# Attention scores from 64-row matmuls, two heads beside each other in the array

**Trace summary.** One profiled execution on the slowest core, in us unless ns is written; L12 is line 12 of the kernel. 1 busy time (PEld: TensorE's weight loads), 2 busy tenths in 40 slices (PEclk: granted clock), 3 DMA queues, 4 the chain that ended last, 5 costly groups with the idle time before them and its releaser, 6 DMA issues.

```text
span 979.0 us, 16260 instructions
## 1 busy us (share of the span) xinstructions
PE 932.9 (95%) x5380; PEld 843.7 (86%) x5381; DVE 500.6 (51%) x1094; ACT 297.6 (30%) x601; POOL 301.5 (31%) x260
## 2 busy tenths in 40 slices
PE   6999999995999999999977999999999999999998
PEld 6999999994888888989866899899899889889888
DVE  7598989886354564554324631631532541551450
ACT  2233333331223232322223423322422422422421
POOL 5376666661073674386732100100010010000000
PEclk9799999995999999999988999999999999999999
DMA  7353353323573675377622000000010010000000
GB/s 296 116 191 125 134 188 129 129 94 113 226 277 103 222 273 192 124 276 276 209 68 62 25 17 24 11 29 24 0 40 24 0 40 24 0 0 32 0 0 32
DMA packets 42146, 101.44 MB, mean 104 GB/s; under 512 B 4552, under 2 KB 24304, under 8 KB 42128
## 3 DMA queue, kind: packets, MB, share of 16 engines
q0 software_dynamic: 19408, 56.83, 16.6%
q1 hardware_dynamic: 18256, 38.29, 11.6%
q10 hardware_dynamic: 4464, 6.10, 1.8%
HBM read 83.31 MB, written 17.89 MB: 103 GB/s over the span
## 4 chain that ended last, share of the span: by engine, by line
PE 81%; DVE 12%; issue 3%; DMA 1%; ACT 1%; DVEq 1%; SPq 0%; POOL 0%; ACTq 0%; POOLq 0%
PE bank L958 19%; PE bank L960 19%; PE bank L959 19%; PE bank L1085 12%; PE bank L1092 3%; DVE RT L694 2%; PE bank L1025 2%; DVE As L760 2%; DVE base L745 2%; PE bank L1051 1%; PE bank L1067 1%; PE bank L1133 1%; DVE St L793 1%; DVE St L784 1%; PE bank L1046 1%
## 5 line engine op out<-in xcount | busy, mean ns | idle before, releaser
L958 PE MATMUL bank<-XFH,GU_high 128*128 128x512 f32 x432 | 168.9, 391 | 1.2 <-DVE XFL L920 1.2
L960 PE MATMUL bank<-XFH,GU_low 128*128 128x512 f32 x432 | 168.8, 391 | 0.0
L959 PE MATMUL bank<-XFL,GU_high 128*128 128x512 f32 x432 | 168.8, 391 | 0.0
L936 DVE TENSOR_TENSOR tt<-bank,hf 128x512 f32<-128x512 f32 x72 | 49.8, 691 | 142.0 <-ACT hf L630 142.0
L515 POOL DMA_INDIRECT YG<-y_sorted,yslot_u x24 | 23.2, 967 | 253.9 <-DVE Yn L913 248.1
L958 PE MATMUL bank<-WOH,HTH 128*128 128x384 f32 x288 | 98.6, 342 | 0.0
L958 PEld LDWEIGHTS bank<-XFH,GU_high 128*128 128x128 f32 x432 | 81.5, 189 | 18.4 <-DVE XFL L920 1.6
L960 PE MATMUL bank<-WOH,HTL 128*128 128x384 f32 x288 | 96.7, 336 | 0.0
L959 PE MATMUL bank<-WOL,HTH 128*128 128x384 f32 x288 | 96.4, 335 | 0.0
L960 PEld LDWEIGHTS bank<-XFH,GU_low 128*128 128x128 f32 x432 | 81.4, 188 | 17.0
L959 PEld LDWEIGHTS bank<-XFL,GU_high 128*128 128x128 f32 x432 | 81.5, 189 | 16.7
(11 more groups left out here) (197 smaller groups left out, 1896.0 us busy)
## 6 DMA issues: line engine op xcount, KB each, us to landing
tok<-in_rkv SPq DMA_DIRECT2D x26, 576.0 KB, 3.8
W_raw<-in_moe_w POOLq DMA_DIRECT2D x12, 768.0 KB, 11.4
W_high<-in_moe_w POOLq DMA_DIRECT2D x12, 768.0 KB, 13.0
Rt<-in_r_t SPq DMA_DIRECT2D x26, 256.0 KB, 3.9
W_raw<-in_moe_w POOLq DMA_DIRECT2D x6, 1024.0 KB, 6.5
W_high<-in_moe_w POOLq DMA_DIRECT2D x6, 1024.0 KB, 8.8
xr<-x_sorted SPq DMA_DIRECT2D x28, 192.0 KB, 3.6
y_sorted<-y_out ACTq DMA_DIRECT2D x27, 192.0 KB, 1.9
```

The costliest lines, as they stand in the source:

```text
L936: dve.tensor_tensor(tt[:, :], bank[f % 2][:, :], hf[:, f % 2, :], ALU.mult)\
L958: pe.matmul(dst, lh, rh, start=first, stop=False)
L959: pe.matmul(dst, lh, rl, start=False, stop=False)
L960: return pe.matmul(dst, ll, rh, start=False, stop=last)
```

**Starting point.**

| what | before |
|---|---|
| time, median of 3 | 980.74 us |
| the profiled execution's own span | 979.0 us |
| TensorE matmul busy in the span | 932.9 us (95%) |
| VectorE busy | 500.6 us (51%) |
| ScalarE busy | 297.6 us (30%) |
| GpSimd busy | 301.5 us (31%) |
| scores (L1025), TensorE busy | 56.2 us, 384 instructions |
| key copies (L544), ScalarE busy | 28.9 us, 50 instructions |

**Computes.**

```python
state = np.zeros((B, H, D, D), dtype=np.float32)
for t in range(S):
    kt, vt, rt = (k[:, :, t], v[:, :, t], r[:, :, t])
    cur = np.einsum('bhd,bhe->bhde', u[None] * kt, vt)
    y[:, :, t] = np.einsum('bhd,bhde->bhe', rt, state + cur)
    state = w[None, :, :, None] * state + np.einsum('bhd,bhe->bhde', kt, vt)
...
x = np.ascontiguousarray(attn_out.transpose(0, 2, 1, 3)).reshape(B * S, H * D)
x = _moe_ref(x=x, **moe_kwargs)
return _moe2_ref(x=x, **moe2_kwargs)
```

**Change tried.** The transposed keys are copied in one instruction, with no zeros beside them, into `KT`. Each head's score matmul takes the 64 rows of its half of the partitions, and the two halves write to two banks: bank 2 has the even heads, bank 3 the odd heads, so `As` is in that order and the products read it so. Both banks are complete with the last pair. The state part of the first pair goes ahead of the wait for the second mask, and the state product of the first pair comes behind it. An expert's number also gets bounds where TensorE reads it.

```diff
-            ("RT", [P, 2, PAIRS, P], F32), ("KTz", [P, PAIRS, 2, P], F32),
+            ("RT", [P, 2, PAIRS, P], F32), ("KT", [P, PAIRS, P], F32),
...
-            constant(pool.memset(KTz[:, :, :, :], 0.0))
+            constant(pool.memset(KT[:, :, :], 0.0))
...
-            def k_beside_zeros(n):
+            def k_columns(n):
                 act.wait_ge(s_tr, n)
-                for hh in range(2):
-                    rows = slice(hh * HS, (hh + 1) * HS)
-                    ins = act.copy(KTz[rows, :, hh, :], cut(bank[0], PAIRS, P)[rows, :, :])
-                ins.then_inc(s_kt, 1)
+                act.copy(KT[:, :, :], cut(bank[0], PAIRS, P)).then_inc(s_kt, 1)
...
-                        for h in range(H):
-                            q = h // 2
-                            mm = pe.matmul(bank[2 + h // 4][:, h % 4 * P:(h % 4 + 1) * P],
-                                           KTz[:, q, h % 2, :], RT[:, i, q, :], start=True, stop=True)
-                            if h % 4 == 3:
-                                mm.then_inc(s_a, 1)
+                        for q in range(PAIRS):
+                            for hh in range(2):
+                                half = slice(hh * HS, (hh + 1) * HS)
+                                mm = pe.matmul(bank[2 + hh][:, q * P:(q + 1) * P], KT[half, q, :],
+                                               RT[half, i, q, :], start=True, stop=True)
+                                if q == PAIRS - 1:
+                                    mm.then_inc(s_a, 1)
...
                         for q in range(PAIRS):
-                            if q % 2 == 0:
-                                pe.wait_ge(s_am, 2 * g + q // 2 + 1)
                             two = slice(2 * q, 2 * q + 2)
                             cols = slice(q * 2 * D, (q + 1) * 2 * D)
+                            if q == 0:
+                                pe.wait_ge(s_am, 2 * g + 1)
                             pe.matmul(bank[5][:, cols], pair(Kh[:, b, two, :]), pair(Vn[:, b, two, :]),
                                       start=True, stop=True)
+                            if q == 0:
+                                pe.wait_ge(s_am, 2 * g + 2)
                             pe.matmul(bank[4][:, cols], RT[:, i, q, :], St[:, b, q, :],
                                       start=True, stop=False)
                             for h in (2 * q, 2 * q + 1):
-                                mm = pe.matmul(bank[4][:, h * D:(h + 1) * D], As[:, h, :],
+                                mm = pe.matmul(bank[4][:, h * D:(h + 1) * D], As[:, h % 2 * PAIRS + q, :],
                                                Vn[:, b, h, :], start=False, stop=(h % 2 == 1))
...
-                e = pe.value_load(te_i[0:1, bass.ds(j, 1)])
+                e = pe.value_load(te_i[0:1, bass.ds(j, 1)], min_val=0, max_val=E)
```

More of the change, by code:

```diff
@@ L89, in attention_moe_glu_kernel @@
         work = at
-        (tok, Rt, Kh, As, RT, KTz, TR, Wn, W128, mask, U_bc, St, Yb, rku, dg,
+        (tok, Rt, Kh, As, RT, KT, TR, Wn, W128, mask, U_bc, St, Yb, rku, dg,
          dgv, xTs, sq_junk, Vt, Ft, TK, emb8, emb_sq, emb_n, ones, zeros,
@@ L538, in _ @@
         def _(act):
-            def k_beside_zeros(n):
+            def k_columns(n):
                 act.wait_ge(s_tr, n)
-                for hh in range(2):
-                    rows = slice(hh * HS, (hh + 1) * HS)
-                    ins = act.copy(KTz[rows, :, hh, :], cut(bank[0], PAIRS, P)[rows, :, :])
-                ins.then_inc(s_kt, 1)
+                act.copy(KT[:, :, :], cut(bank[0], PAIRS, P)).then_inc(s_kt, 1)
             act.wait_ge(s_pool0, 11)
-            k_beside_zeros(1)
+            k_columns(1)
             act.wait_ge(s_esq, 1)
@@ L557, in _ @@
                         g = B * c + b
-                        k_beside_zeros(g + 2)
+                        k_columns(g + 2)
                         act.wait_ge(s_xt, g + 1)
```

**Forecast.** The prediction took VectorE to pace the attention loop, with TensorE reaching the chain only at low clock. From 980.7 us it took 4.5 us for shorter low-clock scores and added 1.5 us for more clock falls: 977.7 us, range 971.5 to 986.

**After the run.** Run time went up by 1.9%.

The changed kernel took 1011.72 us (median of four runs, 998.84 to 1019.88) beside 980.2 us for the kernel before (four runs, 978.71 to 984.01). The reported ratio is 1.0193 (95% interval 1.0159 to 1.0228), because it leaves out the two longest runs (1019.88 and 1019.67 us, mean granted clock 0.92) as slow ones and compares the two others (998.84 us at 0.95, 1003.77 us at 0.946) with the kernel before. The medians of all four stand 3.2% apart; the time follows the mean granted clock from run to run, and even the shortest run is 14.8 us above the longest of the kernel before. The profile is that of the 998.84 us run, with a span of 997.2 us against 979.0 us: 18.2 us more.

A forecast was written before the change was run, and what follows sets the result against it.

The forecast's parts named there:

- no change beyond 0.5% as the likeliest case: Whole kernel: within 0.5% was given 0.50, faster by over 0.5% 0.27, slower by over 0.5% 0.23.
- VectorE paces a tile at full clock: Attention loop, a tile about every 8 us: VectorE reaches the masks after the scores end, so shorter scores buy nothing.
- a low-clock piece of the scores: Attention stage's chain of waits: five pieces of 3.1 to 3.7 us, each shrinking to about 1.8 us if heads overlap.
- the gain that was counted from this, 4.5 us: Attention loop: shorter low-clock scores save 0.8 us for each of four pieces and 1.3 us for the first.
- the 1.3 us for the first piece: Start of the attention loop: the first low-clock piece meets a loop without routing work and saves 1.3 us.
- The 0.8 us for each later piece: Attention loop: each of the four other low-clock pieces of the scores saves 0.8 us.
- 1.5 us for more falls: Attention loop: TensorE idles about 1 us longer each tile, so the clock falls more often; 1.5 us charged.
- what one cost before (1.09 us): Attention loop before: two tiles with low-clock scores took 17.13 us against 16.04 us for the next two.
- The strongest way to a slower kernel: Attention loop: longer idle lowers the clock in 12 tiles during products behind the masks, 14 us, 995 us; no separate chance.
- the sum: Whole kernel: 980.7 - 4.5 + 1.5 = 977.7 us.
- the scalar copy and the cleared buffer: Scalar copy falls from two instructions to one but has slack, cleared buffer is half as large: 0 us.

**Why the prediction was wrong.**

The prediction was 977.7 us, no change beyond 0.5% as the likeliest case; the kernel took 1011.72 us, and each of its four runs (998.84 to 1019.88 us) lies outside the range of 971.5 to 986 us.

The main cause is TensorE's clock: once it has fallen to 1.2 GHz in the attention loop, it no longer returns within a tile after the scores are shortened, so that two tiles in a row take 12.1 and 12.3 us instead of 8.0. In the profiled run TensorE was busy for all 16.00 us from 132 to 148 us at a granted clock of 0.50; before, the same stretch had 1.00. With the scores issued twice (still 64 rows, 2.06 us a tile) the kernel took 988.63 us, and with the saved 1 us filled by needless matmuls of 128 columns 985.36 us, against 989.55 us for the kernel before with only the change's new bounds on the expert's number. The clock costs about 12 us by the two shorter runs (998.84 and 1003.77 us) against those 989.55 us, 13 us by the profiled runs, and 22 us by the median of all four.

- That VectorE paces a tile at full clock, so that shorter scores buy nothing there: right. The scores fell from 2.05 to 1.16 us, VectorE reached the masks as before, and a tile still took 8.0 us. The Trainium skill, TensorEngine Tiling (Array Packing), section "Theoretical Speedup", gives up to 2x for a contraction of 64 rows or fewer; the trace shows 1.77x for the scores (2.05 to 1.16 us) and none for the tile.
- That a low-clock piece of the scores shrinks to about 1.8 us: about right where the clock is low, 1.70 to 2.08 us against 3.1 to 3.7. Of the gain that was counted from this, 4.5 us, the 1.3 us for the first piece came true (1.28 us ahead at 42 us). The 0.8 us for each later piece did not: the changed kernel was 2.1 us ahead at 113 us, but the rest of that lead came at about 82 us, where only the kernel before had a fall, and the first fall of its own lost it all.
- That low-clock pieces stay as short and as many as before, plus 1.5 us for more falls: this is the step that failed. It priced a fall by what one cost before (1.09 us), where the clock was back when that tile's 3.43 us of scores had passed. After the change the first fall behind the start of the loop lasted from about 128 to 155 us, and VectorE's own sums of two tiles, four tiles apart in the chain of waits, went from 33.2 us apart (115.28 to 148.45 us) to 40.5 us (113.22 to 153.74 us). The falls were not more frequent but fewer, two against four behind the start of the loop in the profiled runs; it is their length that costs. What the shortened work itself did for the clock's return was not asked.
- The strongest way to a slower kernel was named with the right part, the clock, and the wrong mechanism and size. It had about 1 us more of idle time a tile lower the clock for half of the tiles at 1.2 us each, 995 us; that this comes near the shorter runs is luck. The profile shows only 0.19 us more idle time a tile at full clock, and idle time did not do it: from 52 to 116 us the changed kernel had more of it than before (busy for 57.97 us of 64 against 60.19) and a clock of 1.00 throughout, and filling it with matmuls of 8 columns gave 1031.59 us. Each whole tile at low clock costs over 4 us, not 1.2.
- The bounds on the expert's number were in the diff and had no term in the sum. They put a 151 ns group of register operations and an assertion between two expert tiles on the engine that bounds that stage: 9.82 us a tile instead of 9.60, 6 us in all. The kernel before with the bounds alone took 989.55 us, 1.0088 times as long (1.0056 to 1.0121). With this term the sum would have been 983.7 us (977.7 and 6).
- That the scalar copy and the cleared buffer are worth nothing: nothing speaks against it. No run takes them alone, but kernels with the single copy (988.63 us with the scores issued twice, 985.36 us with the 128-column filler) and with the two copies (989.55 and 986.8 us) lie close together. The new banks and the second wait for the masks show no cost either: with 128-row scores and zeros put back in the new order the kernel took 986.8 us.

In the changed kernel TensorE was busy for 16.00 us of 16.00 from 132 to 148 us, and the granted clock stayed at 0.50. The Trainium skill, TensorE: Matmul & The Clock Gate, section "Part 1: The HAM clock gate", says that "the default state is throttled, and activity releases the throttle". For the busy time that a profile shows this trace disagrees: those 16.00 us released nothing.

What stays open: why the clock falls at all in a loop that keeps TensorE over 85% busy by the profile, which it does in every one of these kernels and at other times in each profile; why, with about the same time on scores, four matmuls of 128 rows a tile lost more (1040.51 us) than the change's eight of 64 rows; and whether the overlap is worth anything once the clock is held, since the kernel with the filler of 128 columns (982.78 to 995.3 us) and the bounds alone (985.59 to 991.16 us) overlap in their four runs each.

**What to carry to other kernels.**

Before shortening matmuls that are off the critical path, look at what the granted clock does around them: in a loop of mostly narrow matmuls the wide ones may be the work that brings the clock back, as here, and then cutting them costs more than they took. Read the clock and the busy time together, since an engine shown 100% busy may be working at half clock. And price every line of a diff that sits between two tiles on the engine that bounds a stage, even a bound on a loaded value: 0.22 us times 27 tiles was 6 us here.

**What the runs showed of the hardware.**

- Full busy time in the profile did not bring back TensorE's clock. With five needless matmuls a tile of 128 rows and 8 columns (1.18 us) it stayed low for 38 and 37 us at a stretch, TensorE 16.00 us of 16.00 busy at 0.50; with four of 128 columns (1.06 us) in the same place the one fall was over in 7 us.
- Two 64-row float32 matmuls on the two halves of the array overlap, into two banks: 16 instructions took 1.16 us against 2.05 us for 16 of 128 rows at full clock, and 2.08 us against 3.75 us where the clock was low all through (both start at about 33 us). The row count did not decide about the clock: with 2.06 us of 64-row scores a tile its low stretches lasted 3 us, as with 2.03 us of 128-row scores, and with 1.14 us of 128-row scores up to 68 us.
- A checked load of a register value on TensorE's queue adds 151 ns of register operations and an 18 ns assertion, and took 0.22 us more for each expert tile (9.82 against 9.60 us).
